# Six chunks of q, k, v on chip in place of three, w2 loads in 4 KB runs, and ten identity matmuls, in a kernel of linear attention and two expert layers

**Trace summary.** The page is one execution under the profiler, slowest core; times in us unless marked ns, Lnnn a source line. Parts: engine busy times, 40 slices in busy tenths (PEclk is TensorE's granted clock), DMA queues, the critical chain, the costliest instruction groups (busy, mean ns, idle before and its releaser), DMA issues.

```text
span 461.3 us, 10972 instructions
## 1 busy us (share of the span) xinstructions
PE 431.4 (94%) x4510; PEld 336.6 (73%) x4510; DVE 219.9 (48%) x440; ACT 155.9 (34%) x309; POOL 139.8 (30%) x144
## 2 busy tenths in 40 slices
PE   4998999998989999999999999999999999999970
PEld 4887878785558679877977797798788777644540
DVE  4565766668741344444463544443444432433141
ACT  2121211115332444443444444443544432202131
POOL 1443432320340334336335333333361060320000
PEclk9999999999789999999999999999999999999995
DMA  8999999999679549388295495593751785999998
GB/s 276 327 337 398 365 391 384 419 428 423 237 255 344 203 154 347 132 254 330 65 332 234 117 367 180 167 371 105 232 170 46 291 307 157 402 377 425 421 364 271
DMA packets 32098, 131.49 MB, mean 285 GB/s; under 512 B 5477, under 2 KB 12286, under 8 KB 24766
## 3 DMA queue, kind: packets, MB, share of 16 engines
q1 hardware_dynamic: 23262, 116.48, 67.6%
q0 software_dynamic: 5200, 7.95, 6.1%
q10 hardware_dynamic: 3600, 6.56, 3.7%
HBM read 117.66 MB, written 13.30 MB: 284 GB/s over the span
## 4 chain that ended last, share of the span: by engine, by line
PE 82%; DMA 13%; DVE 3%; issue 1%; ACT 0%; SPq 0%; POOL 0%; POOLq 0%; DVEq 0%
PE bank L1429 12%; PE bank L1431 11%; PE bank L1430 11%; DMA qkv<-in_qkv 9%; PE gbank L1317 4%; PE ybank L1366 3%; PE ybank L1540 3%; PE ybank L1521 3%; DMA out<-orow 3%; PE gbank L1496 3%; PE ybank L1496 3%; PE bank L1691 3%; PE bank L1340 3%; PE ybank L1382 3%; PE ybank L1476 3%; PE ybank L1359 2%
## 5 line engine op out<-in xcount | busy, mean ns | idle before, releaser
L1429 PE MATMUL bank<-xT_hi,w_hi 128*128 128x432 f32 x256 | 97.5, 381 | 0.0
L1431 PE MATMUL bank<-xT_hi,w_lo 128*128 128x432 f32 x256 | 92.0, 359 | 0.0
L1430 PE MATMUL bank<-xT_lo,w_hi 128*128 128x432 f32 x256 | 91.9, 359 | 0.0
L753 ACT ACTIVATE hT<-bank 128x432 f32<-128x432 f32 x64 | 34.0, 531 | 108.0 <-PE bank L1431 108.0
L646 POOL DMA_INDIRECT slot_logits<-lcur,logit_row_of_row x32 | 36.2, 1131 | 85.6 <-DVE lcur L1101 78.3
L914 DVE TENSOR_TENSOR w_lo<-w_raw,w_hi 128x1024 fp32r<-128x1024 f32 x30 | 36.6, 1222 | 49.3 <-ACT w_hi L713 38.3
L1429 PEld LDWEIGHTS bank<-xT_hi,w_hi 128*128 128x128 f32 x256 | 48.1, 188 | 12.9 <-issue 10.5
L633 POOL DMA_INDIRECT xg<-x_rows,token_of_row x32 | 33.0, 1031 | 70.4 <-PE ybank L1446 40.1
L1431 PEld LDWEIGHTS bank<-xT_hi,w_lo 128*128 128x128 f32 x256 | 48.1, 188 | 2.3
L1430 PEld LDWEIGHTS bank<-xT_lo,w_hi 128*128 128x128 f32 x256 | 48.5, 189 | 1.8
L639 POOL DMA_INDIRECT gate_of_row<-gate_scales,token_of_row x32 | 32.4, 1013 | 43.3 <-DMA gate_scales<-gT 21.0
(11 more groups left out here) (211 smaller groups left out, 634.7 us busy)
## 6 DMA issues: line engine op xcount, KB each, us to landing
qkv<-in_qkv SPq DMA_DIRECT2D x21, 1024.0 KB, 7.7
w_raw<-in_w SPq DMA_DIRECT2D x32, 512.0 KB, 5.3
w<-in_w SPq DMA_DIRECT2D x8, 2048.0 KB
units<-in_w2t SPq DMA_DIRECT2D x6, 2048.0 KB, 14.3
units<-in_v SPq DMA_DIRECT2D x12, 1024.0 KB, 15.3
units<-in_v SPq DMA_DIRECT2D x5, 2048.0 KB, 15.3
x_rows<-xrow ACTq DMA_DIRECT2D x25, 256.0 KB, 7.1
out<-orow SPq DMA_DIRECT2D x24, 256.0 KB, 4.4
```

The costliest lines, as they stand in the source:

```text
L753: act.activation(hT[:, m, :], bank[OUT[m % 2]][:, 0:TC], ACT.Relu).then_inc(s_hT, 1)
L1429: pe.matmul(out, wh, xh, start=first_, stop=False)
L1430: pe.matmul(out, wh, xl, start=False, stop=False)
L1431: return pe.matmul(out, wl, xh, start=False, stop=last_)
```

**Old kernel.**

- median of 3 runs: 461.55 us (457.58 to 462.96)
- profiled execution, its own time: 463.15 us
- its span, first to last instruction: 461.3 us
- mean granted TensorE clock: 0.978
- PE busy: 431.4 us, 94%
- DVE, ACT, POOL busy: 219.9, 155.9, 139.8 us
- moved by DMA: 131.49 MB

**Computes.**

```python
# 1: attention with a decaying state, 4 batches, 8 heads, 768 positions, head size 64
state = gamma * state + k_t (outer) v_t
y_t   = scale * q_t @ state
# 2: x = y as 3072 rows of 512; one of 8 experts for each row
logits = x @ w_gate;  e = argmax(logits)
out    = softmax(logits)[e] * sigmoid(x @ w_output_gate)[e] * (relu(x @ w1[e]) @ w2[e])
# 3: 32 slots, 4 for each of 8 experts, with phi of 512 x 32
logits = x @ phi;  slots = softmax_over_rows(logits).T @ x
out    = softmax_over_slots(logits) @ (relu(slots @ w1[e]) @ w2[e])
```

**Patch.** There are six qkv tiles. Three lie where they were; the fourth lies in the place of `xT_hi` and `xT_lo`, and the fifth and sixth in the place of `h_rows`, all of which are first written after attention. Loads 3, 4 and 5 wait for nothing, and load i of a later chunk waits for chunk i - 6. The three `xrow` tiles stay three. Transposed w2 of experts 2, 3 and 4 is loaded in four pieces of 512 KB each (4 KB in each partition) in place of one transfer of 2 MB. PE does six matmuls of 128 columns on an identity before `gates(T)` and four before the bf16 matmuls of routing; nothing reads their results. The semaphores of the w2 loads are used again for later loads.

```diff
-NB = 3
+NB, FIRST, XB = 6, 3, 3
...
-        qkv = [put(f"qkv{i}", [4, D], at=a) for i in range(NB)]
+        qkv = [put(f"qkv{i}", [4, D], at=a) for i in range(3)]
+        qkv.append(put("qkv3", [4, D], at=[x_area]))
+        in_rows = [rows_area]
+        qkv += [put(f"qkv{i}", [4, D], at=in_rows) for i in (4, 5)]
...
-            for i in range(NB):
+            for i in range(FIRST):
                 load_first(i)
 
             def load(i):
-                sp.wait_ge(s_av, i - NB + 1)
+                if i >= NB:
+                    sp.wait_ge(s_av, i - NB + 1)
                 sp.dma_start(qkv[i % NB][:, :, :], qkv_h[i]).then_inc(s_qk[i % NB], 16)
...
-            load_wT(2)
+            for n in range(2 * NP, 3 * NP):
+                load_wT_piece(n)
             load_w1(0, 2)
             load_w1(0, 3)
             sp.wait_ge(s_av, T)
-            load_wT(3)
-            load_wT(4)
+            for n in range(3 * NP, THIN * NP):
+                load_wT_piece(n)
...
                     mm.then_inc(s_av, 1)
+            for _ in range(6):
+                pe.matmul(bank[0][:, 0:P], turn[:, 0, 0:P], turn[:, 0, 0:P], start=True, stop=True)
             gates(T)
...
             w2_parts(0)
             pe.wait_ge(s_c16, 1)
+            for _ in range(4):
+                pe.matmul(bank[1][:, 0:P], ident, ident, start=True, stop=True)
             pe.wait_ge(s_r, routed("hsum"))
```

More of the change, by code:

```diff
@@ L188, in program @@
         hT = put("hT", [FT, TC], at=b)
+        rows_area = b[0]
         hrow = put("h_rows", [NS, FF], at=b)
@@ L213, in program @@
         yscale = put("yscale", [PAIRS, P], at=a)
-        xrow = [put(f"xrow{i}", [D], at=a) for i in range(NB)]
+        xrow = [put(f"xrow{i}", [D], at=a) for i in range(XB)]
         lparts = put("gate_parts", [KT, 2 * NE], at=a)
@@ L346, in program @@
         s_qk = [sem(f"s_qk{i}") for i in range(NB)]
-        s_kv = [sem(f"s_kv{i}") for i in range(NB)]
-        s_xst = [sem(f"s_xstored{i}") for i in range(NB)]
+        s_kv = [sem(f"s_kv{i}") for i in range(FIRST)]
+        s_xst = [sem(f"s_xstored{i}") for i in range(XB)]
         s_w1 = [sem(f"s_w1_raw{i}") for i in range(NP)]
         s_w2 = sem("s_w2")
-        s_wT = [sem(f"s_w2_turned{i}") for i in range(NE)]
+        s_wT = [sem(f"s_w2_turned_then_q{i}") for i in range(NE)]
         s_wx = sem("s_w2_phi_extra")
@@ L357, in program @@
         s_v = [sem(f"s_slot_weights{i}") for i in range(NE)]
-        s_q = [sem(f"s_q{i}") if not NE <= i < NE + 4 else s_v[i - NE] for i in range(2 * NE)]
+        s_q = s_wT + s_v[0:4] + [sem(f"s_q{i}") for i in range(NE + 4, 2 * NE)]
+        wT_done = lambda e_: 16 * NP if e_ < THIN else 16
         s_out = [sem(f"s_out{i}") for i in range(8)]
@@ L423, in program @@
         TURN_BANK = (4, 5, 2, 3)
-        ROUTED, SUMMED = 5, 2
+        ROUTED, SUMMED, THIN = 5, 2, 5
         ROW_PARTS = ((0, 8), (8, 16), (16, 20), (20, 24))
@@ L493, in load_q @@
                 sp.dma_start(Q_AT[n], v2_h[half, e_]).then_inc(s_q[n], 16)
-            for r_ in range(T // NB - 1):
-                load(NB * r_ + NB)
+            for r_ in range(T // 3 - 1):
+                load(3 * r_ + 3)
                 if r_ < 2:
                     load_w1(0, r_)
-                load(NB * r_ + NB + 1)
+                load(3 * r_ + 4)
                 if r_ > 0:
                     load_wT_piece(r_ - 1 if r_ <= NP else 2 * r_ - NP - 1)
-                load(NB * r_ + NB + 2)
-                if NP <= r_ < T // NB - 2:
+                load(3 * r_ + 5)
+                if NP <= r_ < T // 3 - 2:
                     load_wT_piece(2 * r_ - NP)
@@ L622, in _ @@
                                            bc(const[:, C_SD:C_SD + PAIRS].unsqueeze(2), [P, PAIRS, HD]), ALU.mult).then_inc(s_sd, 1)
-                    pool.wait_ge(s_kv[par], 16)
+                    if par < FIRST:
+                        pool.wait_ge(s_kv[par], 16)
                     pool.wait_ge(s_qk[par], 16 * (bt * (CH // NB) + c // NB + 1))
@@ L646, in scatter_logits @@
                 pool.indirect_dma_start(lt_d, bass.IndirectOffsetOnAxis(ap=at, axis=0), lcur[0:SUB, s, 0:SLOTS], None).then_inc(s_ltst, 16)
-            for par in range(NB):
-                pool.wait_ge(s_xst[par], 16 * (T // NB + 1 + (par == 0)))
+            for par in range(XB):
+                pool.wait_ge(s_xst[par], 16 * (T // XB + 1 + (par == 0)))
             pool.wait_ge(s_r, routed("idx"))
@@ L726, in _ @@
                 for c in range(CH):
-                    keep(bt * CH + c, c % NB, bt * (CH // NB) + c // NB + 1)
+                    keep(bt * CH + c, c % XB, bt * (CH // XB) + c // XB + 1)
                     if c == 3:
@@ L738, in _ @@
             act.activation(lparts[:, :, :], gbank[:, :, P:TG], ACT.Copy).then_inc(s_lparts, 1)
-            act.wait_ge(s_xst[0], 16 * (T // NB + 1))
+            act.wait_ge(s_xst[0], 16 * (T // XB + 1))
             act.activation(xrow[0][:, :].rearrange("p (k t) -> p k t", t=P), gbank[:, :, 0:P], ACT.Copy).then_inc(s_gev, 1)
@@ L1352, in _ @@
                     gates(i)
-                    pe.wait_ge(s_kv[par], 16)
+                    if par < FIRST:
+                        pe.wait_ge(s_kv[par], 16)
                     if c < CH - 1:
@@ L1368, in _ @@
                     mm.then_inc(s_av, 1)
+            for _ in range(6):
+                pe.matmul(bank[0][:, 0:P], turn[:, 0, 0:P], turn[:, 0, 0:P], start=True, stop=True)
             gates(T)
             def w2_parts(e_):
-                pe.wait_ge(s_wT[e_], 16 * NP if e_ < 2 else 16)
+                pe.wait_ge(s_wT[e_], wT_done(e_))
                 if e_ == 2:
@@ L1638, in second_product @@
                     pe.wait_ge(s_hm, e_ + 1)
-                pe.wait_ge(s_q[n], 32 if NE <= n < NE + 4 else 16)
+                pe.wait_ge(s_q[n], 16 + (wT_done(n) if n < NE else 16 if n < NE + 4 else 0))
                 for m in range(2):
```

**Outcome.** Change in run time: -0.68%.

| | before | after |
|---|---|---|
| median of the runs made together | 461.85 us (457.58 to 465.66, 20 runs) | 458.37 us (455.97 to 459.88, 20 runs) |
| profiled execution, its own time | 463.15 us | 458.10 us |
| span | 461.3 us | 456.2 us |

The ratio of the times is 0.9932, with a 95% interval of 0.9911 to 0.9952. The kernel is faster by 0.7%, which is more than the interval and less than 1%. The forecast was 456.9 us. The profiled pair differs by 5.05 us and the medians by 3.5 us: the runs of before scatter over 8 us, and the profiled one lies 1.3 us above their median. So the pair of traces shows where time went in one execution each, and a term of less than 1 us in it is not safe by itself.

The account below looks back on a forecast made before the run. PE was taken to carry most of the chain of waits, DMA the rest. 4.1 + 1.05 + 0.7 - 0.4 = 5.45 us off 463.15 (457.7) or 461.55 (456.1); the middle, 456.9 us, was forecast, range 453.3 to 461.0.

Parts of the forecast that it names:

- rival 1: Attention: the early transfer rate does not rise, so six tiles bring only 2.3 to 2.9 us; 458.4 us, chance 0.25.
- Part 1: Attention: earlier loads remove PE's qkv waits; 4.1 us gained, between bounds of 2.9 and 4.5.
- Part 2: Routing: the last x store lands in 7.1 us, not 11.8, so the first gather starts at about 120.6, not 122.24.
- rival 4: Attention: x stores starve in the full queue and each chunk waits 0.6 us; 470.7 us, chance 0.06.
- Part 3: Routing: identity matmuls make the chain behind them 1.0 us later; together with Part 2 a gain of 1.05 us.
- Part 4: Clock in routing: 0.7 us gained at the second fall, 0.4 us lost at the first fall.
- first fall: Routing, clock down to 1.2 GHz at 117 us: expected again, perhaps lasting longer, priced at -0.4 us.
- second fall: Routing, clock down at 131 us after turns waiting for gathers: even chance to stay high, worth 0.7 us.
- rival 3: Routing: the clock stays at 2.4 GHz for `w2_parts(2)` and (4), 1.9 us more gain; 455.0 us, chance 0.2.

Follow-up runs that it names:

- shifted kernels: 24 tiny matmuls put ahead of PE's loop: on the changed kernel 457.81 us; on its six tiles alone (no identity matmuls, 16 KB runs) 456.51 us.
- quiet queue: The changed kernel, but loads 6 and later wait at least until chunk 4 is done: 460.66 us, ratio 0.9979 to the kernel before.
- late start: The changed kernel, but loads 3 to 8 wait for chunk i - 3 as before, later ones for chunk i - 6: 458.78 us, ratio 0.9932.
- last pair of experiments: Six tiles, no identity matmuls, 24 tiny matmuls ahead of PE's loop: with 16 KB runs 456.51 us, with 4 KB runs 453.00 us.

**Why the prediction was right, and where it was not.**

The time, 458.4 us, lies in the range and 1.5 us above the forecast. Whether it would be faster by over 1% or within 1% was left nearly open, and it came out within 1%, at 0.7%. It is also the very time of rival 1, 458.4 us, whose mechanism the traces refute, so the time alone tells nothing of the mechanism. The medians cannot check terms of 1 us, so the steps are held against the traces.

**Part 1, six tiles, 4.1 us: mis-sized, 3.06 measured.** The last `xT` starts at 103.57 in place of 106.63. The mechanism held. The early rate rose to 419 and 420 GB/s, so rival 1 was wrong, and the qkv waits went altogether, all 4.5 us. With loads as before the time was before's. What failed is the sentence "What is late next: PE itself, 3.93 us a chunk". Late next was PE's program, 1.21 + 1.65 = 2.86 us, less the 0.32 that was there before. The first two chunks gave 0.83 back, by the clock's earlier rise and not by the loads. That makes 4.5 - 2.54 + 0.83 = 2.8 of 3.06; 0.3 us I can't place. The loads' own share is the 2.23 us from the third chunk on, about half of the 4.1, and the shifted kernels got back the other 2.7 that the program's waits took. The 0.32 us "issue" wait stood in the trace of before, on the same queue of transfers that the change was about to fill, and I took no notice of it.

**Part 2, 4 KB runs.** The store's landing was right: 6.8 us for 7.1. The gather was to start within 0.5 us behind the indices and started 1.17 behind; in the eight traces where the indices came last it was 1.16 to 1.17, and in the six where the store did, the gather started 1.06 to 1.08 us behind its landing. I had left out the time between the last release and the start of the gather. It cost nothing here, as PE was the later one. The quicker store brought nothing either: with 16 KB runs, where it took 10.3 us, the gather started 1.20 us behind the indices. So the part is worth nothing that shows in the changed kernel. With 16 KB runs the landing varied from 9.6 to 11.8 us, and only where it came well behind the indices did it matter: 1.0 us of PE's waiting in the last pair of experiments. The x stores took up to 9.0 us, so rival 4 had no ground.

**Part 3, identity matmuls, -1.0 us: -0.86 measured**, in both directions, by the bf16 matmuls 5.30 against 4.44 us behind the end of attention. `w2_parts(4)` began 131.35 - 127.24 = 4.11 us earlier. Less the 3.06 of attention that is 1.05, the gain that part 2 and 3 together were given. But it holds 0.32 us that `w2_parts(2)` and `(3)` lost to the clock, which the prediction counted in part 4. Without it parts 2 and 3 brought 1.37 us: PE's waits for gathers among the turns, 0.53 and 1.01 us before, went.

**Part 4, the clock, +0.3: +1.0 measured, by luck as far as the runs tell.** The first fall came again, and it lasted a little longer: from the start of `w2_parts(2)` to the end of `(3)` it took 5.51 us against 5.19, a loss of 0.32 where I had 0.4. The second fall did not come, worth 3.25 - 1.92 = 1.33 us. That is half of rival 3, and it made up for the program's waits in the profiled run. No run shows that the change brought it. The second fall stands in the trace of before alone; in the 13 others `w2_parts(4)` took 1.92 or 1.93 us. Among them is the kernel before with 24 small matmuls ahead of its loop, where PE waited 0.82 and 1.07 us among the turns, and the quiet queue:

```profile
129.75 0.59 PE L1459 MATMUL ybank<-const,xg 108*128 108x108 f32 x4 [1.16 <-DMA xg<-x_rows,token_of_row]
130.27 1.92 PE L1393 MATMUL ybank<-units,phi 128*32 128x512 f32 x16
```

The kernel before had:

```profile
130.53 0.89 PE L1446 MATMUL ybank<-const,xg 108*128 108x108 f32 x4 [1.01 <-DMA xg<-x_rows,token_of_row]
```

So waits among the turns do not suffice for a second fall, and my reason for it is not borne out; what decided is open. What the Trainium skill, TensorE: Matmul & The Clock Gate, Part 1, says of activity keeping the clock released is neither shown nor refuted here. I held against it that PE was not idle ahead of the first fall. But it was busy for 0.57 of the microsecond ahead of it, from 114 to 115 us, and in the trace of before for 0.57 of 116 to 117, a window that my rows left out. The ten identity matmuls in earlier waits did not prevent the fall: it came with them and without.

The sum by the traces is 3.06 + 1.37 + 1.01 = 5.44 us up to the main loop, and the prediction had 5.45 by errors that cancel: part 1 was 1.0 too high, the others together 1.0 too low. Behind the main loop 0.3 us were lost. Of the profiled pair's 5.05 us, 0.83 (the first two chunks) and 1.33 (the second fall) are the clock in these two traces, and no run ties them to the change; that leaves 2.9. The medians differ by 3.5 us: the profiled run of before lay above its median. I had allowed that some of this distance was made of the waits that go, and took the middle, 456.9; the measured time is 1.5 us above it.

Open: whether the 16 KB transfers are PE's program is shown by the waits moving with the code and going with the full queue, but no row names PE as their owner. In 20 such waits of 13 traces PE went on 1.2 to 1.8 us behind the end of such a transfer. (One of them, 1.05 us without the identity matmuls, the profile puts on a qkv load, which had landed 0.45 us before PE went on.) The transfers themselves took no longer in the full queue (0.98 and 0.89 us) than at 23.46 and 26.91 us in the kernel before (0.95 and 1.91), so if the full queue delays them, it is ahead of their start, and no row shows that. The transfers of that queue later on (one at 58.73 us in the changed kernel) stopped nobody. That the first wait has to do with the full queue too rests on the late start alone, where PE waited 0.18 us there and for the load. Why the third transfer is asked for so early or late was not tried.

**What to carry to other kernels.**

When transfers are issued earlier, look for everything else that uses the same engines and was never late before: stores, and the program itself in the first pass of a long loop. An "issue" wait in the trace, however short, is the place to look, and moving a few harmless instructions ahead tells whether it is the program. And price each part of a change against what is last there with the other parts in: the same 4 KB runs were worth nothing where the indices came last, and took 1.0 us of waiting away, in one pair of traces, where the store did. Compare more than one pair of traces before a clock effect is put down to a change: 2.2 of the 5.05 us between these two were such effects.

**What the runs showed of the hardware.**

- PE's first pass through a long loop waited up to 1.75 us at a time for nothing that the profile shows, 1.2 to 1.8 us behind the end of a 16 KB transfer of the "instruction" queue, with the data transfers at a share of 1.02 in the changed kernel. The waits moved with the code (2, 24 or 40 matmuls ahead of the loop), and the second went when the share fell to 0.53.
- 1 MB and 512 KB transfers with runs of 8 and 4 KB kept 416 to 425 GB/s in the windows from 12 to 96 us. The last 256 KB store landed in 6.1 to 7.0 us beside 4 KB runs, and in 9.6 to 11.8 beside 16 KB runs.
- A gather on POOL started 1.16 to 1.17 us behind DVE's write of its indices where these came last (eight traces), and 1.06 to 1.08 us behind the landing of the last store where that did (six).
- The second chunk took 3.93 to 4.96 us for the same work in different kernels. The windows read a granted clock of 1.00 throughout, also where 16 matmuls took 1.92 us that take 1.05 at the high level and took 1.93 at a recorded 0.50: ahead of the trace's first clock record the reading is no measurement.
- The granted clock fell between 111 and 120 us in each of the 14 traces, with identity matmuls in PE's earlier waits or without. It fell once more ahead of the main loop in one of them.
